# The next block's mixes moved ahead in the value stage, in four buffers instead of two

## The diff under test

The mixes of the next block go through four buffers, the two `x_f` and the two `relu` tiles of the key stage, which are free between two key stages. The first four mixes (scaling and adding) are begun in the unit ahead of the value stage (the last of r0, the last of y0), before the gate tiles or the output tiles of that unit. The first value unit makes their high and low parts and mixes the other four, the second makes the parts of those, and the third has none. The waits for free buffers follow: a mix in a `relu` tile waits for the squares of the last key stage, and the first two rectified tiles of the next key stage wait for the last two low parts.

```diff
--- before.py
+++ after.py
@@ -110,6 +110,14 @@
         up_lo = sb("up_lo", [P, FC, TB], F32R)
         xm_hi, xm_lo = up_lo[:, 0:2 * C, :], up_lo[:, 2 * C:4 * C, :]
 
+        def mixed(blk, n):
+            if blk and n % 4 >= 2:
+                return relu[n % 2][:, :]
+            return x_f[n % 2][:, :, :].rearrange("p b n -> p (b n)")
+
+        def by_batch(a):
+            return a.rearrange("p (b n) -> p b n", b=B)
+
         def flat(a):
             return a.rearrange("p b n -> p (b n)")
 
@@ -190,7 +198,7 @@
                 G_USE[(kind, blk, tile)] = len(G_USE)
             HALVES.append((HALVES or [0])[-1] + (kind in "kc"))
         G_ORDER = list(G_USE)
-        MIX_IN = (((0, 2), (2, 1)), ((3, 1), (4, 2)), ((6, 2),), ())
+        AHEAD_OF_V = {FIRST[("v", blk)] - 1: blk + 1 for blk in range(NBLK - 1)}
         BY_TOKEN = {"r": RU, "v": VU, "y": YU}
 
         def g_bank(use):
@@ -714,16 +722,18 @@
         def act_mix(ac, blk, n0, count=2):
             for n in range(n0, n0 + count):
                 c, m = n % C, 2 * C * blk + n
-                if m >= 2:
-                    ac.wait_ge(x_lo, m - 1)
+                if n in (2, 3):
+                    ac.wait_ge(sq, FK * blk)
+                else:
+                    ac.wait_ge(x_lo, m - 1 if blk == 1 and n < 2 else m - 3)
                 ac.wait_ge(xT_done, x_ready(blk, c))
                 one = omk if n < C else omr
-                ac.activation(x_f[n % 2][:, :, :], xT[:, c, :, blk * HB:(blk + 1) * HB], ACT.Copy, scale=one[:, c:c + 1]).then_inc(mix_a, 1)
+                ac.activation(by_batch(mixed(blk, n)), xT[:, c, :, blk * HB:(blk + 1) * HB], ACT.Copy, scale=one[:, c:c + 1]).then_inc(mix_a, 1)
 
         def act_mix_hi(ac, blk, n0, count=2):
             for n in range(n0, n0 + count):
                 ac.wait_ge(mix_f, 2 * C * blk + n + 1)
-                ac.activation(xm_hi[:, n, :], flat(x_f[n % 2][:, :, :]), ACT.Copy).then_inc(x_hi, 1)
+                ac.activation(xm_hi[:, n, :], mixed(blk, n), ACT.Copy).then_inc(x_hi, 1)
 
         def act_h(ac, blk, f):
             ac.wait_ge(sq, FK * blk + f + 1)
@@ -745,8 +755,10 @@
             else:
                 ac.wait_ge(unit, u + 1)
             if kind == "k":
-                if FK * blk + tile >= 2:
+                if tile >= 2:
                     ac.wait_ge(sq, FK * blk + tile - 1)
+                elif blk:
+                    ac.wait_ge(x_lo, 2 * C * (blk + 1) - 1 + tile)
                 ac.activation(relu[tile % 2][:, :], g_bank(use), ACT.Relu).then_inc(relu_done, 1)
                 if tile:
                     act_h(ac, blk, tile - 1)
@@ -802,6 +814,8 @@
                 kind, i, blk = UNITS[u]
                 if u - 2 in V_LAST:
                     act_z(ac, V_LAST[u - 2])
+                if u in AHEAD_OF_V:
+                    act_mix(ac, AHEAD_OF_V[u], 0, 4)
                 if kind in "kc":
                     act_evacuate(ac, u, 0)
                     act_evacuate(ac, u, 1)
@@ -809,10 +823,11 @@
                     act_h(ac, blk, FK - 1)
                 elif kind == "r" and i == RU - 1:
                     act_gate(ac, u)
-                if kind == "v" and blk + 1 < NBLK:
-                    for n, count in MIX_IN[i]:
-                        act_mix(ac, blk + 1, n, count)
-                        act_mix_hi(ac, blk + 1, n, count)
+                if kind == "v" and blk + 1 < NBLK and i == 0:
+                    act_mix_hi(ac, blk + 1, 0, 4)
+                    act_mix(ac, blk + 1, 4, 4)
+                elif kind == "v" and blk + 1 < NBLK and i == 1:
+                    act_mix_hi(ac, blk + 1, 4, 4)
                 if u + NW < NU:
                     act_weights(ac, u + NW)
                 if u in V_LAST:
@@ -877,14 +892,14 @@
         def dve_mix(ve, blk, n0, count=2):
             for n in range(n0, n0 + count):
                 c, m = n % C, 2 * C * blk + n
-                f, mu = x_f[n % 2], muk if n < C else mur
+                f, mu = by_batch(mixed(blk, n)), muk if n < C else mur
                 ve.wait_ge(mix_a, m + 1)
-                ve.scalar_tensor_tensor(f[:, :, :], xT[:, c, :, blk * HB + 1:(blk + 1) * HB + 1], mu[:, c:c + 1], f[:, :, :], ALU.mult, ALU.add).then_inc(mix_f, 1)
+                ve.scalar_tensor_tensor(f, xT[:, c, :, blk * HB + 1:(blk + 1) * HB + 1], mu[:, c:c + 1], f, ALU.mult, ALU.add).then_inc(mix_f, 1)
 
         def dve_mix_lo(ve, blk, n0, count=2):
             for n in range(n0, n0 + count):
                 ve.wait_ge(x_hi, 2 * C * blk + n + 1)
-                ve.tensor_tensor(xm_lo[:, n, :], flat(x_f[n % 2][:, :, :]), xm_hi[:, n, :].bitcast(F32), ALU.subtract).then_inc(x_lo, 1)
+                ve.tensor_tensor(xm_lo[:, n, :], mixed(blk, n), xm_hi[:, n, :].bitcast(F32), ALU.subtract).then_inc(x_lo, 1)
 
         def dve_h(ve, blk, f):
             ve.wait_ge(h_hi_done, FK * blk + f + 1)
@@ -997,6 +1012,8 @@
                 kind, i, blk = UNITS[u]
                 if u - 2 in V_LAST:
                     dve_z(ve, V_LAST[u - 2])
+                if u in AHEAD_OF_V:
+                    dve_mix(ve, AHEAD_OF_V[u], 0, 4)
                 if kind in "kc":
                     dve_evacuate(ve, u, 0)
                     dve_evacuate(ve, u, 1)
@@ -1004,10 +1021,11 @@
                     dve_h(ve, blk, FK - 1)
                 elif u in V_LAST:
                     dve_x1(ve, u)
-                if kind == "v" and blk + 1 < NBLK:
-                    for n, count in MIX_IN[i]:
-                        dve_mix(ve, blk + 1, n, count)
-                        dve_mix_lo(ve, blk + 1, n, count)
+                if kind == "v" and blk + 1 < NBLK and i == 0:
+                    dve_mix_lo(ve, blk + 1, 0, 4)
+                    dve_mix(ve, blk + 1, 4, 4)
+                elif kind == "v" and blk + 1 < NBLK and i == 1:
+                    dve_mix_lo(ve, blk + 1, 4, 4)
                 if kind == "c" and i == 4:
                     dve_std(ve, blk)
                 if kind == "y" and i == YU - 1:
```

## What the kernel has to compute

```python
x_prev = np.concatenate([np.zeros((B, 1, D), dtype=np.float32), x[:, :-1, :]], axis=1)
xk = mu_k * x + (1.0 - mu_k) * x_prev
xr = mu_r * x + (1.0 - mu_r) * x_prev
k = np.maximum(xk @ w_k, 0.0)
v = k * k @ w_v
r = 1.0 / (1.0 + np.exp(-(xr @ w_r)))
x = r * v
...
xn = (x - mu) / np.sqrt(var + 1e-06) * g_ln
ch = np.maximum(xn @ w_ch1, 0.0) @ w_ch2
return x + ch
```

## The kernel as it stood

| | before |
|---|---|
| time, median of 3 | 536.3 us (536.11 to 536.8) |
| time of the profiled execution | 536.06 us |
| its span | 534.0 us |
| TensorE matmuls busy | 523.6 us, 98% |
| VectorE busy | 208.8 us, 39% |
| ScalarE busy | 248.9 us, 47% |
| GpSimd busy | 235.2 us, 44% |

### Its profile

How to read it: one execution, slowest core, us unless ns; L and a number is a source line. 1 busy time by engine, 2 the same in 40 slices (tenths; PEclk the granted TensorE clock), 3 DMA queues, 4 the chain that set the end, 5 groups by cost and what they waited for, 6 DMA issues and landing times.

```text
span 534.0 us, 7636 instructions
## 1 busy us (share of the span) xinstructions
PE 523.6 (98%) x2752; PEld 422.8 (79%) x2752; DVE 208.8 (39%) x516; ACT 248.9 (47%) x497; POOL 235.2 (44%) x169
## 2 busy tenths in 40 slices
PE   7999999999999999999999999999999999999997
PEld 5878887888778888888887788888888888888885
DVE  6898874526974022200179750222052012221002
ACT  6889884657565434412155654443233213333110
POOL 2467665434433443534435243444433534435341
PEclk9999999999999999999999999999999999999999
DMA  5656651233223323223253223233232235232302
GB/s 177 196 156 193 196 167 48 80 101 97 82 77 96 103 80 118 80 87 110 80 182 94 79 80 113 85 83 115 79 108 87 82 94 183 79 118 80 87 32 79
DMA packets 40983, 56.85 MB, mean 106 GB/s; under 512 B 4080, under 2 KB 25584, under 8 KB 40944
## 3 DMA queue, kind: packets, MB, share of 16 engines
q1 hardware_dynamic: 39072, 53.20, 32.5%
q10 hardware_dynamic: 1872, 3.15, 1.7%
HBM read 53.19 MB, written 3.15 MB: 105 GB/s over the span
## 4 chain that ended last, share of the span: by engine, by line
PE 86%; DVE 8%; ACT 3%; issue 2%; DMA 1%; ACTq 0%; DVEq 0%
PE bank L633 12%; PE bank L636 12%; PE bank L632 12%; PE bank L592 12%; PE bank L579 8%; PE bank L581 8%; PE bank L550 5%; PE bank L530 4%; PE bank L515 4%; PE bank L586 3%; PE bank L584 3%; DVE x_f L882 3%; ACT x_f L721 1%; PE bank L648 1%; DVE stats L919 1%
## 5 line engine op out<-in xcount | busy, mean ns | idle before, releaser
L469 POOL TENSOR_TENSOR wlo<-raw,whi 128x1024 fp32r<-128x1024 f32 x78 | 189.1, 2425 | 249.9 <-PE bank L636 126.7
L712 ACT ACTIVATE whi<-raw 128x1024 fp32r<-128x1024 f32 x75 | 79.4, 1058 | 118.3 <-PE bank L636 118.3
L633 PE MATMUL bank<-whi,up_lo 128*128 128x512 f32 x240 | 94.5, 394 | 0.0
L904 DVE SCALAR_TENSOR_TENSOR up_lo<-bank,up_hi 128x512 fp32r<-128x512 f32 x48 | 33.2, 692 | 114.6 <-ACT up_hi L754 114.6
L632 PE MATMUL bank<-whi,up_hi 128*128 128x512 f32 x192 | 75.8, 395 | 0.0
L636 PE MATMUL bank<-wlo,up_hi 128*128 128x512 f32 x192 | 75.7, 394 | 0.0
L579 PE MATMUL bank<-z_hi,whi 128*128 128x512 f32 x192 | 75.6, 394 | 0.0
L581 PE MATMUL bank<-z_lo,whi 128*128 128x512 f32 x192 | 75.5, 393 | 0.0
L754 ACT ACTIVATE up_hi<-bank 128x512 fp32r<-128x512 f32 x48 | 28.7, 597 | 79.3 <-PE bank L592 79.3
L939 DVE SCALAR_TENSOR_TENSOR x_tok<-bank,rstd,x_tok 128x512 f32<-128x512 f32 x12 | 9.0, 751 | 116.0 <-PE bank L636 116.0
L633 PEld LDWEIGHTS bank<-whi,up_lo 128*128 128x128 f32 x240 | 45.1, 188 | 10.5
(11 more groups left out here) (100 smaller groups left out, 757.2 us busy)
## 6 DMA issues: line engine op xcount, KB each, us to landing
raw<-in_moe_w_ch SPq DMA_DIRECT2D x48, 512.0 KB, 3.6
qk_cell<-in_qk_cells SPq DMA_DIRECT2D x24, 308.0 KB, 3.8
raw<-in_moe_w_k SPq DMA_DIRECT2D x12, 512.0 KB, 3.5
raw<-in_moe_w_v SPq DMA_DIRECT2D x12, 512.0 KB, 3.5
v_cell<-in_v_cells SPq DMA_DIRECT2D x24, 192.0 KB, 2.4
raw<-in_moe_w_r SPq DMA_DIRECT2D x6, 512.0 KB, 3.5
out<-x_tok ACTq DMA_DIRECT2D x12, 256.0 KB, 2.2
counts_i<-in_n_local ACTq DMA_DIRECT2D x1, 1.0 KB, 2.3
```

The lines of the kernel that those rows point to most:

```text
L469: po.tensor_tensor(wlo[u % 2][:, :], raw[u % NW][:, :], whi[u % NW].bitcast(F32), ALU.subtract).then_inc(w_lo, 1)
L633: pe.matmul(o, x_lo_[:, f, ts], hi[:, w], start=False, stop=False, skip_group_check=True)
L712: ac.activation(whi[u % NW], raw[u % NW][:, :], ACT.Copy).then_inc(w_hi, 1)
L904: ve.scalar_tensor_tensor(up_lo[:, tile, :], g_bank(use), 0.0, up_hi[:, tile, :].bitcast(F32), ALU.max, ALU.subtract).then_inc(up_lo_done, 1)
```

## Expected

TensorE was taken to bound the kernel, unbroken except for two 1.3 us waits at the turns; removing both gives 536.3 - 2.6 = 533.7 us, with a range from 533.0 to 535.4 us.

## Measured

Faster: a run takes 0.67% less time than it did.

The kernel after takes 532.59 us (median of 7 runs, 532.34 to 534.6) against 536.24 us before (7 runs beside them): 3.65 us less, a ratio of 0.9933 with a 95% interval of 0.9916 to 0.995. It is faster, and faster than the forecast range of 533.0 to 535.4 us allowed.

What follows compares the result with a forecast made beforehand.

Steps and rivals of the forecast that it cites:

- The path: Turns at line 648: TensorE waits for ScalarE's centring, late because VectorE, busy with mixes, takes the first token tile at 142.38.
- The saving: At the turns: only TensorE's waits come off, 2 x 1.3 = 2.6 us, giving 533.7 us; no work is removed.
- the two listed waits at the turns: Line 648: TensorE's only breaks where the change acts, 1.3 us each, until ScalarE has centred the gated values.
- The moment of the centring: Before the turn: token tiles start at 138.9, 3.5 us earlier, so the centring ends at about 146.8 instead of 150.22.
- the slack behind it: Between centring's end, about 146.8, and TensorE's asking at 149.0: time that can't be turned into gain.
- 0.71 us of a mix: Mixes on ScalarE and VectorE: 16 of 0.71 us remain on ScalarE and the same on VectorE.
- four early mixes: Ahead of the value stage: 2.9 us, holding back only the gates and next weight unit, which have slack.
- The rival: Fourth value unit: weights some 3 us late in both blocks behind eight ScalarE operations, 539.7 us; chance of slower 0.04.

## Afterwards

### Why the direction was right and the time missed the range

**The path: right.** The forecast said that TensorE stands still ahead of the turns (its transposes of the centred token tiles) because VectorE, still busy with the mixes of the third value unit, takes the first token tile too late. The runs show it by adding VectorE instructions to the kernel after, just ahead of the first product (values times gate, for the first token tile). The delay is measured as the start of that product, counted from the start of the value stage; the loss as the lengthening of the value stage, the first key unit and the turn together, over those of the kernel after:

| kernel | product later by (us), block 0 and 1 | TensorE loses (us), block 0 and 1 | time |
|---|---|---|---|
| after | 0, 0 | 0, 0 | 532.59 us |
| after, with 2 extra instructions | 1.20, 1.21 | 0, 0 | 532.33 us |
| after, with 5 | 2.99, 2.98 | 1.38, 1.51 | 535.53 us |
| before the change | 3.41, 3.30 | 1.81, 1.84 | 536.24 us |
| after, with 7 | 4.16, 4.17 | 2.56, 2.70 | 537.9 us |

The centring ends 1.70 us (block 0) and 1.56 us (block 1) ahead of the turn in the kernel after; beyond that slack a microsecond of delay costs a microsecond, to which some 0.1 us comes once TensorE has stood still. The kernel before lies on the same line as the kernels with extra load. That is the main cause of the 3.65 us: in the kernel before the first product came 3.41 and 3.30 us later than in the kernel after, 1.71 and 1.74 us more than the slack, and TensorE lost 1.81 and 1.84 us by it.

**The saving: the step that failed.** The forecast said that TensorE multiplies without a break but for the two listed waits at the turns, took these, 2 x 1.3 = 2.6 us, as the whole gain, and let the range end at 533.0 us. The stall was 3.65 us, in three terms:

- The turns' gaps themselves were 1.46 and 1.43 us, not 1.3. The idle column counts from the shown end of the matmul ahead, 0.39 us behind its start, while undisturbed matmuls start 0.23 us apart. So the column is short by about 0.16 us for each stall. The Trainium skill, page "Perfetto Trace Analysis", section "Tensor Engine Instruction (MATMUL, LD_WEIGHTS)", says that the profiler estimates a matmul's end instead of observing it; this case's trace fits that, with lengths of 0.39 us at a spacing of 0.23, though it shows no true end to compare with.
- There was a second wait, of 0.23 and 0.29 us, at the first matmul of the key stage. The key stage's first bank is that of the first value tile, free only after the first product. It stood in the trace of before: the matmul started at 143.17, 0.46 us behind the one ahead of it, and the first product ended at 143.07. The list of waits doesn't have it, and the forecast put it at nothing. The profile page of the kernel before had a sign of it, 0.2 us of idle time where the same group of the kernel after has 0.0:

```profile
L584 PE MATMUL bank<-up_lo,whi 128*128 128x512 f32 x96 | 38.5, 401 | 0.2
```

- The first matmuls behind a stall come more slowly: 0.06 us in a key unit and 0.06 us in a turn, 0.24 us in all.

In sum 2.89 + 0.52 + 0.24 = 3.65 us. That the second wait is real and has this cause was shown by the kernel with seven extra instructions, where it grew to 0.97 and 1.15 us.

**The moment of the centring: right, the slack behind it too large.** The forecast had the centring end at 146.8 (150.22 less its 3.5 is 146.7), 26.1 us behind the start of the value stage; in the kernel after it is 147.49 - 121.36 = 26.13 us. The slack was taken as 2.2 us and is 1.70: the 149.0 at which TensorE was said to ask for the centred tiles lies 28.3 us behind the start of the stage, with the second wait and the short count of the first in it; undisturbed TensorE asks after 22.26 + 5.57 = 27.83 us. The forecast's 0.71 us of a mix holds for ScalarE; VectorE's had a median of 0.79 us in its row, and its four early mixes took 3.28 us for 2.9. None of the three enters the forecast gain.

**The rival did not come.** The forecast's way to a slower kernel was that the weights of the fourth value unit would come late behind eight ScalarE operations. In the kernel after they are converted by 129.4 on ScalarE and by 136.4 on GpSimd, and that unit starts at 138.1; no wait on weights is listed.

**Which part of the change did it.** The forecast did not tell its parts apart. Without the early start the kernel takes 532.76 us, and with two buffers and only the last two mixes moved, into the key stage, 532.85 us, both the same as the whole change within what these runs tell apart. Four buffers and the early start make VectorE's idle time ahead of the token tile longer (5.49 us, against 1.26 and 2.33 in the other two), which pays nothing here.

### What to carry to other kernels

When the bounding engine stands still at a point, size the stall by the spacing of its starts, against the same stretch undisturbed, and not by the idle column; then look for what else hangs on the same late event, such as a bank that it frees, since small waits beside the large one go into the gain as well. A range drawn from the listed waits alone is open on the faster side. And once the late engine is early enough to idle ahead of the hand-over, further moves of its work are worth nothing: look for the smallest edit that gets it there, here moving two mixes that are needed only a stage later.

### What the hardware showed beside that

A VectorE mix takes 0.75 us alone, and up to 2.90 us beside GpSimd's conversion of weights. From the kernel before, VectorE and GpSimd:

```profile
131.68 3.56 DVE L882 SCALAR_TENSOR_TENSOR x_f<-xT,mur,x_f 128x512 f32<-128x512 f32 x2
...
132.12 2.58 POOL L469 TENSOR_TENSOR wlo<-raw,whi 128x1024 fp32r<-128x1024 f32 x1 [2.97 <-PE bank L636]
...
143.25 2.42 POOL L469 TENSOR_TENSOR wlo<-raw,whi 128x1024 fp32r<-128x1024 f32 x1 [2.73 <-PE bank L636]
...
144.12 0.69 DVE L917 TENSOR_TENSOR x_tok<-bank,gate 128x512 f32<-128x512 f32 x1
```

Of the two mixes, the first, begun before the conversion, took its 0.75 us; the second, begun at 132.56 in the middle of it, took 2.69 us and ended 0.55 us behind the conversion (134.70). The product of the values, which reads PSUM and the gate, took its usual 0.69 us in the middle of another. The Trainium skill, page "SBUF — State Buffer", section "Who interferes with whom", has VectorE and GpSimd share one pair of ports under an exclusive lock; the trace agrees in that the second mix lasts until the conversion is over.

This bears on the stall. The last mix ahead of the first product met such a conversion in both blocks; in block 0 it is the second of these two:

```profile
137.51 3.56 DVE L882 SCALAR_TENSOR_TENSOR x_f<-xT,mur,x_f 128x512 f32<-128x512 f32 x2 [0.87 <-ACT x_f L721]
137.68 2.85 POOL L469 TENSOR_TENSOR wlo<-raw,whi 128x1024 fp32r<-128x1024 f32 x1 [2.98 <-PE bank L636]
```

It took 2.90 us, 2.15 us more than alone. An estimate from the table of delays: without these 2.15 us the first product of the kernel before would have been 1.26 and 1.15 us later than in the kernel after, inside the slack of 1.70 and 1.56. The kernel after still has a mix of 2.90 us in each value stage, but earlier (127.52 to 130.42 in block 0), where VectorE has time. No run here took the conversion away, so this stays a reading of the traces.

TensorE's granted clock differs between executions in the first microseconds. The stretch from 8 to 12 us, in the columns time, TensorE busy, granted clock, share of the DMA engines, GB/s, before and after:

```profile
8.00:12.00 4.00, 3.25 (x26) 1.00 0.42 163
```

```profile
8.00:12.00 4.00, 4.00 (x20) 0.57 0.45 174
```

In the second the clock was mostly at the lower of its two levels, 1.2 GHz, after a stretch (4 to 8 us) in which TensorE was busy for 2.07 of 4 us, where it was 2.64 in the first. It made 20 matmuls there for 26, and the first key matmul started at 84.17 us for 83.49. Four of the experiments' five traces show the same dip, and executions of the kernel before with a mean clock of 0.996 took 536.5 to 536.8 us, where those at 1.000 took mostly 536.0 to 536.3. So it isn't the change's doing.
